# Attention comes out transposed from chunk 1 on, and reaches the model rows through DRAM

### Which function is being tuned?

```python
for t in range(S):                       # per batch and head
    m_new = np.maximum(f_gate[:, :, t] + m, i_gate[:, :, t])
    f_stab = np.exp(f_gate[:, :, t] + m - m_new)
    i_stab = np.exp(i_gate[:, :, t] - m_new)
    m = m_new
    C = f_stab * C + i_stab * outer(v_t, k_t)
    n = f_stab * n + i_stab * k_t
    denom = np.maximum(np.abs(n @ q_t), 1.0)
    y[:, :, t] = sigmoid(o_gate_t) * (C @ q_t) / denom
x = y as rows of 320                     # 3072 x 320
x = ((x @ w1) * (x @ w2) @ w3) @ w_out                          # 320 -> 1024 -> 1024 -> 320
out = max(max(x @ w1b, x @ w2b), x @ w3b) @ w_outb              # 320 -> 768 -> 320
```

### What was edited?

From chunk 1 on the values (and the state) are the stationary operand, 66 columns a head, and the weighed scores (and queries that carry the decay since the chunk's start) move, 128 columns a head; both add up in one bank, with the head's dimensions on the partitions. The state's update goes to a bank of its own. The four scores of the next quad are put between the four heads of this one. GpSimd multiplies the queries with the decay, which comes broadcast from DRAM (written there once, early on), and ScalarE and VectorE split that product. VectorE multiplies with the gate in the transposed layout, a quad at a time. The result and the normaliser's row are written to DRAM, the normalisers of a chunk are read back as 32 rows, their reciprocals written and read back broadcast over the rows of the model; VectorE multiplies them into the rows read back. The transposes, and the normaliser and gate steps of each quad, stay for chunk 0 alone. Tiles share memory so that it fits: the faded queries' buffer lies on the one for the returned rows.

```diff
+DW = 66
+VW = HQ * DN + DW - DN
+EN = DIM + 1
+FROM_1 = QUADS
...
+
+        def state_cols(k, h):
+
+            o = (h % 2) * (CW // 2) + (k * PAIRS + h // 2) * DN
+            return c_st[:, o:o + DW]
+
...
+            def load_fading(c, k):
+
+                slot = k % 2
+                if k < 2:
+                    if isinstance(c, int) and c == 1:
+                        sp.wait_ge(s["turned"], 3)
+                    else:
+                        sp.wait_ge(s["x_ok"], 3 * c)
+                else:
+                    sp.wait_ge(s["qe_ok"], split(quad(c, k)) - 1)
+                sp.dma_start(e_s[:, slot, :], e_d[c, k].partition_broadcast(ST)).then_inc(e_in[slot], 16)
+
+            def load_gate(c, k):
+
+                slot = k % 2
+                if isinstance(c, int) and c == 1 and k < 2:
+                    sp.wait_ge(s["og_zero"], 1)
+                else:
+                    sp.wait_ge(s["evacuated"], quad(c, k) - 1)
+                sp.dma_start(og_t[0:DIM, slot, :], ogT[c, k]).then_inc(og_in[slot], 16)
+
+            def ship(c, k):
+
+                b, half, slot = k // QPB, k % QPB, k % 2
+                r0 = slot * 2 * 32
+                sp.wait_ge(s["evacuated"], quad(c, k) + 1)
+                sp.dma_start(n_d[c, half * HQ:(half + 1) * HQ, b, :].unsqueeze(0),
+                             y_t[r0 + DIM:r0 + EN, :].rearrange("o (h t) -> o h t", t=L)).then_inc(y_out[slot], 16)
+                sp.dma_start(y_d[c, half * HQ * DIM:(half + 1) * HQ * DIM, b * L:(b + 1) * L].rearrange("(h d) t -> d h t", d=DIM),
+                             y_t[r0:r0 + DIM, :].rearrange("d (h t) -> d h t", t=L)).then_inc(y_out[slot], 16)
+
+            def bring_n(c):
+                for slot in range(2):
+                    sp.wait_ge(y_out[slot], 16 * QUADS * c)
+                sp.dma_start(n_all[:], n_d[c].rearrange("h b t -> (h b) t")).then_inc(s["n_in"], 16)
+
+            def bring_y(c):
+                for u in range(2):
+                    sp.dma_start(x_raw[:, u, :], y_d[c, u * P:(u + 1) * P, :]).then_inc(x_in[u], 16)
+                for half in range(2):
+                    sp.dma_start(x_raw[half * REM:(half + 1) * REM, 2, :], y_d[c, 2 * P:MODEL, :]).then_inc(x_in[2], 16)
+
+            def send_r(c):
+                sp.wait_ge(s["r_ok"], c)
+                sp.dma_start(r_d[c].rearrange("h (b t) -> (h b) t", t=L), n_all[:]).then_inc(s["c_in"], 16)
+
+            def bring_r(c):
+                sp.wait_ge(s["c_in"], stacked(c) - (16 * C_LOADS if final(c) else 0))
+                for u in range(3):
+                    for half in range(2 if u == 2 else 1):
+                        for h, a, z in head_rows(u):
+                            sp.dma_start(f32(xT[half * REM + a:half * REM + z, u, 1, :]),
+                                         r_d[c, h].partition_broadcast(z - a)).then_inc(x_in[u], 16)
 
...
             def body(c, last_stored):
-                for k in range(QUADS):
+                first = isinstance(c, int) and c == 0
+                if not first:
+                    bring_n(c)
+                    bring_y(c)
+                    send_r(c)
+                    stack_state(c)
...
+                    stack_state(c)
+                elif last_stored:
+                    store_group(c - 1)
+                for k in range(2):
+                    load_fading(c + 1, k)
+                for k in range(2, QUADS):
+                    load_quad(c + 1, k)
+                    load_fading(c + 1, k)
+                    load_values(c + 1, k)
+                    load_gate(c + 1, k)
+                    ship(c + 1, k - 2)
+                    if first:
+                        for n in loads_beside[k]:
+                            load_piece(n)
+                for k in range(QUADS - 2, QUADS):
+                    ship(c + 1, k)
...
+            def fade_queries(c, k):
+
+                n, slot = quad(c, k), k % 2
+                pool.wait_ge(quad_in[slot], quad_loaded(c, k))
+                pool.wait_ge(e_in[slot], 16 * ((c - 1) * (QUADS // 2) + k // 2 + 1))
+                pool.tensor_tensor(e_s[:, slot, :], e_s[:, slot, :], q_s[:, slot, :], ALU.mult).then_inc(s["qe_raw"], 1)
...
+            def attend(c, k, scoring):
 
                 n, slot = quad(c, k), k % 2
-                first = isinstance(c, int) and c == 0
                 if k == 0:
-                    wait(pe, s["c_in"], 16 * C_LOADS * c)
+                    pe.wait_ge(s["c_in"], stacked(c - 1))
+                    if isinstance(c, int) and c == 1:
+                        pe.wait_ge(s["pads_ok"], 2)
                 pe.wait_ge(s["ones_ok"], n + 1)
+                wait(pe, s["evacuated"], n)
                 if not final(c):
                     pe.wait_ge(s["kw_ok"], n + 1)
-                wait(pe, s["evacuated"], n)
+                    for j in range(PAIRS):
+                        mm(across(tbank[0:PAIR, 0:HQ * DN])[:, :, j, :],
+                           kw_s[:, slot, j * PAIR:(j + 1) * PAIR], values(slot, 2 * j, 2 * DN), True, True)
                 pe.wait_ge(s["weighted"], n + 1)
+                pe.wait_ge(s["qe_ok"], split(n) + 1)
+                if scoring:
+                    scores_ready(c, k + 1)
                 for h in range(HQ):
-                    hs, hd = slice(h * L, (h + 1) * L), slice(h * DN, (h + 1) * DN)
-                    last = mm(ybank[:, hd], sc_s[:, slot, hs], vn_s[:, slot, h, :], True, True)
-                    if not first:
-                        last = mm(ybank[:, HQ * DN + h * DN:HQ * DN + (h + 1) * DN], q_st[:, slot, hs],
-                                  c_st[:, h % 2, k, h // 2, :], True, True)
-                if not final(c):
-                    for j in range(PAIRS):
-                        last = mm(across(ybank[0:PAIR, 2 * HQ * DN:3 * HQ * DN])[:, :, j, :],
-                                  kw_s[:, slot, j * PAIR:(j + 1) * PAIR], vn_s[:, slot, 2 * j:2 * j + 2, :], True, True)
-                last.then_inc(s["attended"], 1)
-
-            def turn(c, u):
-
-                pe.wait_ge(s["y_ok"], QUADS * (c + 1) - (1 if u == 0 else 0))
+                    hs = slice(h * L, (h + 1) * L)
+                    mm(ybank[0:DW, hs], state_cols(k, h), qe_st[:, hs], True, False)
+                    last = mm(ybank[0:DW, hs], values(slot, h, DW), sc_s[:, slot, hs], False, True)
+                    if h == HQ - 1:
+                        last.then_inc(s["attended"], 1)
+                    if scoring:
+                        score(c, k + 1, h)
+
...
+            def qe_hi(c, k):
+                n, slot = quad(c, k), k % 2
+                act.wait_ge(s["qe_raw"], split(n) + 1)
+                act.wait_ge(s["attended"], n)
+                act.activation(qe_st[:], e_s[:, slot, :], ACT.Identity, scale=q_low[0:ST, :]).then_inc(s["qe_hi"], 1)
...
+            def fadings():
+                act.wait_ge(s["rest_ok"], 4 + REST)
+                act.activation(g_f[:, L:SEQ], g_phi[:, L:SEQ], ACT.Exp).then_inc(s["e_exp"], 1)
...
             def evacuate(c, k):
 
-                n = quad(c, k)
-                def y3(j, rows=P):
-                    return ybank[0:rows, j * HQ * DN:(j + 1) * HQ * DN].rearrange("p (h d) -> p h d", d=DN)
-                mine_h = heads[:, k % 2]
-                since = since_now[:, k * HQ:(k + 1) * HQ].unsqueeze(2).broadcast_to([P, HQ, DN])
-                if k == 0:
-                    dve.wait_ge(s["now_ok"], 2 * c)
+                n, slot = quad(c, k), k % 2
+                r0 = slot * 2 * 32
                 dve.wait_ge(s["attended"], n + 1)
-                dve.tensor_tensor(mine_h, y3(1), since, ALU.mult).then_inc(s["scaled"], 1)
                 if not final(c):
+                    if k == 0:
+                        dve.wait_ge(s["now_ok"], c)
                     for j in range(PAIRS):
                         mine = state[:, :, k, j, :]
                         dve.scalar_tensor_tensor(out=mine, in0=mine, scalar=fade_now[:, k * PAIRS + j:k * PAIRS + j + 1],
-                                                 in1=across(ybank[0:PAIR, 2 * HQ * DN:3 * HQ * DN])[:, :, j, :],
-                                                 op0=ALU.mult, op1=ALU.add)
-                dve.wait_ge(s["scaled"], n - QUADS + 1)
-                dve.tensor_tensor(mine_h, mine_h, y3(0), ALU.add).then_inc(s["evacuated"], 1)
-
-            def normaliser(c, k):
-
-                n = quad(c, k)
+                                                 in1=across(tbank[0:PAIR, 0:HQ * DN])[:, :, j, :], op0=ALU.mult, op1=ALU.add)
+                dve.wait_ge(s["gate_ok"], n + 1)
+                wait(dve, y_out[slot], 32 * ((c - 1) * (QUADS // 2) + k // 2))
+                dve.scalar_tensor_tensor(out=y_t[r0:r0 + EN, :], in0=og_t[0:EN, slot, :], scalar=1.0, in1=ybank[0:EN, :],
+                                         op0=ALU.add, op1=ALU.mult).then_inc(s["evacuated"], 1)
+
+            def normalisers(c):
+
+                dve.wait_ge(s["n_in"], 16 * c)
```

(137 more changed lines are left out.)

165 lines of the change are left out of this document (110 added, 55 removed).

### Where does the old version spend its time?

How to read it: one execution, slowest core, us unless ns; L and a number is a source line. 1 busy time by engine, 2 the same in 40 slices (tenths; PEclk the granted TensorE clock), 3 DMA queues, 4 the chain that set the end, 5 groups by cost and what they waited for, 6 DMA issues and landing times.

```text
span 683.6 us, 10708 instructions
## 1 busy us (share of the span) xinstructions
PE 675.2 (99%) x3487; PEld 566.1 (83%) x3487; DVE 399.6 (58%) x857; ACT 291.6 (43%) x610; POOL 133.1 (19%) x161
## 2 busy tenths in 40 slices
PE   8999999999999999999999999999999999999997
PEld 6798888888888888888888888888888888888785
DVE  7589988744766724667743676753566743322423
ACT  1666766424555322645422665422645422222211
POOL 4433333330243200134200043200023100000000
PEclk9999999999999999999999999999999999999999
DMA  7888775261455210545410355410154100100001
GB/s 235 271 246 233 179 204 162 60 172 39 120 133 153 70 38 1 143 125 123 117 38 0 97 130 145 126 38 0 57 139 124 45 0 1 39 0 1 0 1 38
DMA packets 39078, 65.71 MB, mean 96 GB/s; under 512 B 4180, under 2 KB 21908, under 8 KB 39044
## 3 DMA queue, kind: packets, MB, share of 16 engines
q1 hardware_dynamic: 38532, 64.57, 34.7%
q10 hardware_dynamic: 512, 0.70, 0.3%
HBM read 58.00 MB, written 4.03 MB: 91 GB/s over the span
## 4 chain that ended last, share of the span: by engine, by line
PE 96%; DMA 2%; DVE 1%; ACT 0%; issue 0%; SPq 0%; DVEq 0%; ACTq 0%
PE ring L579 56%; PE acc L579 24%; PE ybank L579 10%; PE sbank L579 3%; DMA qk_s<-in_qkT 1%; PE tbank L579 1%; PE tbank L686 1%; DMA w1o_raw<-in_wout 1%; DVE gm L1201 0%; DVE hid L1220 0%; ACT gm L882 0%; SPq L372 0%; DVEq L73 0%; ACT left L882 0%; ACT stage L882 0%
## 5 line engine op out<-in xcount | busy, mean ns | idle before, releaser
L579 PE MATMUL ring<-x1T,mx_hi 128*128 128x512 f32 x432 | 152.7, 394 | 0.5 <-ACT left L882 0.5
L579 PE MATMUL ring<-xT,ab_hi 128*128 128x512 f32 x384 | 136.6, 396 | 0.0
L535 POOL TENSOR_TENSOR decay_s<-decay_s,causal 128x512 f32<-128x512 f32 x41 | 54.4, 1328 | 345.5 <-DMA qk_s<-in_qkT 334.6
L882 ACT ACTIVATE gm<-hid 128x512 fp32r<-128x512 f32 x84 | 53.1, 632 | 160.1 <-DVE hid L1220 123.5
L579 PE MATMUL acc<-gm,wp 128*128 128x512 f32 x384 | 96.9, 395 | 0.0
L579 PEld LDWEIGHTS ring<-x1T,mx_hi 128*128 128x128 f32 x432 | 81.1, 188 | 18.5 <-ACT left L882 0.9
L882 ACT ACTIVATE left<-ring 128x512 f32<-128x512 f32 x84 | 50.0, 595 | 90.8 <-PE ring L579 90.7
L1201 DVE TENSOR_TENSOR gm<-hid,gm 128x512 fp32r<-128x512 f32 x84 | 59.5, 708 | 47.1 <-ACT gm L882 47.1
L579 PEld LDWEIGHTS acc<-gm,wp 128*128 128x128 f32 x384 | 71.7, 188 | 16.0
L579 PEld LDWEIGHTS ring<-xT,ab_hi 128*128 128x128 f32 x384 | 72.2, 188 | 14.8 <-DVE hid L1208 0.3
L579 PE MATMUL ring<-x1T,mx_lo 128*128 128x512 f32 x216 | 84.1, 389 | 0.0
(11 more groups left out here) (165 smaller groups left out, 952.6 us busy)
## 6 DMA issues: line engine op xcount, KB each, us to landing
qk_s<-in_qkT SPq DMA_DIRECT2D x40, 480.0 KB
decay_s<-phi_d SPq DMA_DIRECT2D x41, 256.0 KB, 4.4
kg_s<-in_kg SPq DMA_DIRECT2D x40, 160.0 KB, 5.5
vn_s<-in_vn SPq DMA_DIRECT2D x48, 84.0 KB, 2.0
w_raw<-in_w3T SPq DMA_DIRECT2D x7, 512.0 KB, 5.7
out_y<-stage SPq DMA_DIRECT2D x11, 256.0 KB, 2.2
c_st<-c_part SPq DMA_DIRECT2D x24, 105.0 KB
stage<-in_wmax SPq DMA_DIRECT2D x6, 384.0 KB, 4.1
```

The source lines that it names most:

```text
L535: pool.tensor_tensor(d4, d4, causal[:].unsqueeze(1).broadcast_to([P, HQ, L]), ALU.add).then_inc(s["masked"], 1)
L579: return pe.matmul(o, l, r, start=start, stop=stop)
L882: return act.activation(o, i, ACT.Copy)
```

### How long did it take before?

| | |
|---|---|
| median of 3 runs | 684.25 us |
| span of the profiled execution | 683.6 us |
| TensorE matmul busy (PE) | 675.2 us, 99% |
| TensorE weight load busy (PEld) | 566.1 us, 83% |
| VectorE busy (DVE) | 399.6 us, 58% |
| ScalarE busy (ACT) | 291.6 us, 43% |
| GpSimd busy (POOL) | 133.1 us, 19% |
| granted TensorE clock | 9 tenths or more in all 40 slices |
| chain that ended last | PE 96%, DMA 2%, DVE 1% |

### What happened to the run time?

Change in run time: +6.9%.

The changed kernel takes 731.55 us (median of 4 runs, 730.26 to 735.11), the kernel before 684.4 us in the same comparison (683.57 to 684.57): ratio 1.069, 95% interval 1.066 to 1.072.

What follows compares the result with a forecast made beforehand. TensorE was taken to bound the kernel (matmuls busy 99% of the span). 684.25 us less 22.5 for cheaper quads and removed transposes, plus 3 of boundary stalls, gave 664.5 us, range 656 to 674.

Steps and rivals of the forecast that it cites:

- a wait of this queue as a risk: Strongest opposing case: the in-order transfer queue delays VectorE and TensorE 5 us or more every chunk, about 690 us; slower 0.09.
- 0 to 2 us of stall in each of four boundaries, 3 us in all: At chunk boundaries: the decayed queries' load starts only after the next chunk's returned rows are done, adding 3 us.
- The extra work on VectorE and GpSimd fits in their idle time: Whole kernel: added work on VectorE and GpSimd was claimed to fit their idle time, with no time added.
- The trip through DRAM has half of block 2, and should fit: Block 2: four transfers in a row, 2 to 5 us each, were to fit in some 22 us.
- the prediction's rate: Transposes on TensorE: 60 of them, at 0.11 us a pass, were counted as 6.5 us.
- The saving on TensorE: Quads and removed transposes on TensorE: 16 us and 6.5 us, together 22 to 23 us off.
- weight loads set the pace: A head's matmuls before the change: three weight loads of 128 columns, some 0.10 us each, bound it, not moving columns.
- the score's load hides behind a value pass: Changed quads: the score's 128-column load hides behind a value pass, so the score needs another 0.06 to 0.11 us.
- four heads at 0.34 us and 0.29 for the state's update: Quad on TensorE: a head with its score takes 0.34 us after the change; the state's update took 0.29 before.
- 0.4 us a quad: Quads on TensorE: each falls from 2.02 to about 1.6 us; times 40 quads, 16 us.
- the transposes' 6.5 us: TensorE: removing 60 transposes, 9.0 us busy in overlapping records, was to save 6.5 us.

### Why was the prediction wrong?

The prediction said 664.5 us (656 to 674), faster than the 684.4 us of the kernel before; the kernel took 731.55 us, 47 us more than before. Stages are told from one profiled execution of each kernel, 45.9 us apart.

- **The main cause of the outcome: new waits inside one in-order transfer queue.** The change put a quad's gate load and the shipping of its result, both waiting for a late result of VectorE, into SyncE's queue ahead of transfers that needed nothing of the kind: the rows of the next quad, and in chunk 0 the weight pieces and the state. With the issues only reordered (rows and pieces ahead of gate and shipping, and the first gates of chunk 0 behind the state) the kernel took 695.32 us instead of 731.55: 36 of the 47 us. The prediction counted a wait of this queue as a risk, for the reciprocals or the late queries, at 690 us and the same in every chunk, and gave slower 9 in 100. It did not name what the waits hit: plain loads, held up behind the gate and the shipping. The Trainium skill ("DMA: Bandwidth & Descriptors", section "Anatomy of one DMA — SWDGE (gpsimd) path") says that any semaphore wait happens on the issuing sequencer before dispatch, and that the transfer engines themselves wait for none. The trace of the changed kernel agrees: between 51.5 and 59.35 us SyncE issues nothing, while it waits for the gate's tile.

- **The failed step: "0 to 2 us of stall in each of four boundaries, 3 us in all".** It looked for what comes back only where one chunk meets the next. There it was nearly right: TensorE waited 0.95 to 1.2 us at the first quad of each of chunks 1 to 4, some 4 us in all. The losses were where it had no term, inside the stages: 13.9 us over the first blocks of chunks 1 to 4, since the next quad's queries were issued 3.7 us after the weighing that their transfers had waited for, where it had been 0.7 us, and a loop of some 16 us over two quads no longer fitted in two steps of 7.24 us. Moving the rows ahead, and nothing else, took 17 us off these four blocks (the whole kernel took 723.63 us, as chunk 0 lost 8 us by it).

- **Chunk 0 was not looked at.** The prediction had no term for it, and it lost 31.5 us of the 45.9. Four things met there. The queue stood still for 8 us at its start, and TensorE waited 7.5 us for the state. TensorE's granted clock then was down: with it at 0.50, the lower of its two levels (1.2 instead of 2.4 GHz), the first quad's four heads with their scores took 2.6 us where the second's took 1.4. The queue stood still again, for 9 us, because the next queries go into a buffer that GpSimd's new product had yet to read. And later steps waited for a piece of weights issued behind the shipping. With the start reordered alone block 1 of chunk 0 fell from 87.7 to 78.5 us, with the pieces moved alone to 81.3, with all orders changed to 68.3 (61.7 in the kernel before). Each gain depends on the others: with rows and start changed but the pieces left in their place it was 90.2 us, and ScalarE waited 25.6 us for pieces.

- **"The extra work on VectorE and GpSimd fits in their idle time" was true of sums and not of latency.** VectorE was busy 59% of the span after 58%, GpSimd 28% after 19%. But the split of the decayed queries was put behind the splits of the next quad's, on both engines, so its wait for those rows became TensorE's. With the GpSimd product cut to 32 of 512 columns (1568 to 579 ns) the kernel took 719.1 us: it is a link in the loop, worth some 12 us while the loop is too long. Some of that may be VectorE, whose splits of the keys and of the decayed queries fell from 920 to 861 and from 835 to 760 ns; its split of the queries kept its 0.95 us. With the product whole and only the order of issue changed the kernel took 695.32 us, so the product was not the main cause.

- **"The trip through DRAM has half of block 2, and should fit" was nearly right.** The second blocks of chunks 1 to 4 took as long as before in sum: VectorE waited 2.2 us in all for the broadcast reciprocals, and TensorE, up to 0.8 us a time, 0.4 to 1.4 us a block for a gated tile or a freed ring bank. By its size that is most of the 1.3 us a chunk that the transposes had cost by the prediction's rate; no run separates the two.

- **The saving on TensorE was there in the quads, and a little too large.** That weight loads set the pace and that the score's load hides behind a value pass fit what was measured: a quad fell from 2.02 to 1.67 us, a step from about 7.6 to 7.24. The prediction's own terms, four heads at 0.34 us and 0.29 for the state's update, give 1.65 us; it rounded to 1.6 and so counted 0.4 us a quad where its terms give 0.37. A weight load recorded 190 ns for 128 columns and 138 ns for 66. The Trainium skill ("TensorE: Matmul & The Clock Gate", section "LDWEIGHTS (loading the stationary operand)") says that a load's time goes by its columns, about columns / 1.2 in ns: 107 and 55 ns. The records are 83 ns longer each, but their difference, 52 ns, is the page's. As for the sum, 40 quads at 0.35 us are 14 us and not 16, and of the transposes' 6.5 us little arrived. Even with the order mended the four first blocks were each only 0.9 us shorter than before, where eight quads would give 2.8: in chunk 2, for one, TensorE now waited 1.0 us for the first decayed queries and 0.6 us at the last quad, where the kernel before had no wait.

What is open: the 11 us by which the reordered kernel is still slower than the kernel before (695.32 against 684.08 us). Its profiled execution was its slowest, 13.6 us longer than that of the kernel before. By stages these lie in chunk 0 (block 1 6.6 us, block 2 5.1 us) and before it (5.2 us), less 3.5 us gained in the first blocks of chunks 1 to 4. The stage before chunk 0 has the same order in all the changed kernels and took 58.8 to 64.7 us in them, so its 5.2 us can't be put down to the order. In chunk 0 TensorE waits 4.6 us for the first decayed queries, and five times, up to 1.4 us, in block 2. Those were read from the trace, not tried: another queue for the shipping, or an earlier load of the decays into memory of its own, would be the tests.

### What carries over to other kernels?

A transfer queue is a program in order: a transfer that waits for a late result delays all that stand behind it. Before adding one, write down for each queue which wait stands in front of each prefetch, close the loop from landing to the next issue, and compare its length with the steps it spans; put what waits longest last. Do so for the first stage by itself, where other loads share the queue, and count the expected gain only after that.

### What did the runs show of the hardware?

- A transfer costs the issuing queue time of its own even when nothing is waited for: 0.3 to 0.4 us for most, 0.66 us for the one-row store of the normalisers, 5.1 us for the six that stack the state. A step has eight transfers instead of four, and that was part of the delay: 331.94 - 329.48 = 2.5 us for four issues ahead of the queries.
- A single wait of 7.5 us cost more than itself, because the granted clock was down behind it: four heads and scores took 84.06 - 81.42 = 2.6 us there (to the start of the next tile) at a granted clock of 0.50, and 92.94 - 91.51 = 1.4 us ten us later at 1.00.
- VectorE's split of the queries, two operands in SBUF, took 0.68 us in most steps of the kernel before and up to 1.1 us or so where it began during GpSimd's mask of the decay: 1.13 us at 287.04 us there, 1.06 us at 331.66 us in the changed kernel (mask from 330.87, 1.30 us), and 1.04 us with GpSimd's product short. In the changed kernel the queries come late, the mask and the split follow on the same landing, and most steps of block 1 have the slow split: it is in part an effect of the late loads. With the order mended its mean was 744 ns, where it had been 949. The Trainium skill ("SBUF — State Buffer", section "Who interferes with whom") says that an instruction of VectorE with two inputs in SBUF contends with one of GpSimd that reads SBUF; by that rule the traces agree.
